# Three small transfers of an mLSTM and expert kernel issued by ScalarE instead of SyncE

## What was changed

The three transfers leave SyncE's stream, where they stood between the loads of step 4 and the output gates of chunk 2, with their two waits. The same transfers, with the same waits and the same semaphore, are issued by ScalarE after its output gate of step 1, ahead of its decays for step 3.

```diff
@@ SyncE @@
             load_queries(4)
             load_values(4)
-            sp.wait_ge(cum_clear, 1)
-            sp.wait_ge(late_parts, 1)
-            for part in range(3):
-                sp.dma_start(cum3[32 * part:32 * part + 2 * H, EARLY:NC], l_parts[:, part]).then_inc(late_cum_in, 16)
             load_output_gates(2)
             load_mlp_piece(1)
@@ ScalarE @@
+            def late_sums():
+
+                act.wait_ge(cum_clear, 1)
+                act.wait_ge(late_parts, 1)
+                for part in range(3):
+                    act.dma_start(cum3[32 * part:32 * part + 2 * H, EARLY:NC], l_parts[:, part]).then_inc(late_cum_in, 16)
+
             def output_gates(n):
@@ ScalarE, step(n) @@
                 output_gates(n)
+                if n == 1:
+                    late_sums()
```

## The program it belongs to

```python
# attention, for each position t
m_new = max(f_gate[t] + m, i_gate[t])
f_stab, i_stab = exp(f_gate[t] + m - m_new), exp(i_gate[t] - m_new)
C = f_stab * C + i_stab * outer(v[t], k[t])      # D x D per head
n = f_stab * n + i_stab * k[t]
y[t] = sigmoid(o_gate[t]) * (C @ q[t]) / max(abs(n . q[t]), 1)
# MLP on x of 1536 x 320, inner width 1536
x = ((x @ w_a) * (x @ w_b)) @ w_out
# four experts, inner width 1024; p is normalised over the experts
out = sum over e of p[:, e] * (relu(x @ w1[e]) @ w2[e])
```

## The kernel as it stood

| what | value |
|---|---|
| time, median of 3 runs | 601.79 us (599.25 to 602.24) |
| the profiled execution: its own time | 600.08 us |
| the profiled execution: span | 598.0 us |
| TensorE matmuls busy | 589.8 us (99%) |
| TensorE weight loads busy | 545.3 us (91%) |
| VectorE busy | 207.3 us (35%) |
| ScalarE busy | 156.2 us (26%) |
| GpSimd busy | 198.8 us (33%) |
| granted TensorE clock | 1.0 of full speed |
| SyncE's one wait for the late sums | 2.5 us |

### One profiled run, no edit

One profiled execution on the slowest core, in us unless ns is written; L12 is line 12 of the kernel. 1 busy time (PEld: TensorE's weight loads), 2 busy tenths in 40 slices (PEclk: granted clock), 3 DMA queues, 4 the chain that ended last, 5 costly groups with the idle time before them and its releaser, 6 DMA issues.

```text
span 598.0 us, 14619 instructions
## 1 busy us (share of the span) xinstructions
PE 589.8 (99%) x6339; PEld 545.3 (91%) x6339; DVE 207.3 (35%) x392; ACT 156.2 (26%) x356; POOL 198.8 (33%) x200
## 2 busy tenths in 40 slices
PE   8999999999999999999999999999999999999997
PEld 5787788888999999989999999999999999999996
DVE  8676544255313422242313132322313231313232
ACT  6887531223212322132111111211111211111120
POOL 7878899984000000038500068200285000000000
PEclk9999999999999999999999999999999999999999
DMA  7986323231000000003200013100031000001011
GB/s 203 275 242 163 98 81 94 70 102 58 1 1 2 1 1 1 1 19 98 81 1 2 1 54 107 36 1 2 12 103 47 1 1 2 2 1 46 1 45 45
DMA packets 19932, 31.46 MB, mean 53 GB/s; under 512 B 3456, under 2 KB 12736, under 8 KB 19872
## 3 DMA queue, kind: packets, MB, share of 16 engines
q1 hardware_dynamic: 19840, 30.51, 17.7%
q10 hardware_dynamic: 32, 0.05, 0.0%
HBM read 28.43 MB, written 1.97 MB: 51 GB/s over the span
## 4 chain that ended last, share of the span: by engine, by line
PE 95%; DVE 2%; DMA 1%; issue 1%; ACT 0%; SPq 0%; DVEq 0%; POOL 0%; ACTq 0%; POOLq 0%
PE bank L706 46%; PE bank L873 28%; PE bank L771 11%; PE bank L522 2%; PE bank L571 2%; PE bank L679 1%; PE bank L510 1%; PE bank L601 1%; DMA cum<-l_parts 1%; PE bank L555 1%; PE bank L651 1%; PE bank L493 1%; PE bank L541 0%; DMA g_f<-gates 0%; PE bank L587 0%
## 5 line engine op out<-in xcount | busy, mean ns | idle before, releaser
L706 PE MATMUL bank<-xx,wab 64*128 64x512 f32 x1740 | 221.3, 387 | 0.0
L706 PEld LDWEIGHTS bank<-xx,wab 64*128 64x128 f32 x1740 | 186.4, 184 | 13.6 <-issue 0.2
L348 POOL TENSOR_TENSOR wab<-raw,zeros 128x768 fp32r<-128x768 f32 (+2 forms) x32 | 40.4, 1262 | 186.0 <-PE bank L771 121.7
L706 PE MATMUL bank<-xx,ex 64*128 64x512 f32 x720 | 89.5, 388 | 0.0
L706 PEld LDWEIGHTS bank<-xx,ex 64*128 64x128 f32 x720 | 73.6, 184 | 5.7 <-ACT prod L1030 0.2
L1323 DVE SCALAR_TENSOR_TENSOR more<-bank,more 128x512 fp32r<-128x512 f32 x48 | 30.9, 686 | 111.7 <-ACT more L1086 111.7
L771 PE MATMUL bank<-act_h,wout 64*128 64x512 f32 x360 | 69.3, 386 | 0.0
L1086 ACT ACTIVATE act_h<-bank 128x512 fp32r<-128x512 f32 x48 | 26.1, 597 | 153.5 <-PE bank L706 153.5
L1256 DVE TENSOR_TENSOR prod<-prod,bank 128x512 f32<-128x512 f32 x36 | 24.7, 687 | 107.7 <-ACT prod L1030 107.1
L1323 DVE SCALAR_TENSOR_TENSOR act_l<-bank,act_h 128x512 fp32r<-128x512 f32 x48 | 30.9, 686 | 75.2 <-ACT act_h L1086 75.2
L1086 ACT ACTIVATE more<-bank 128x512 fp32r<-128x512 f32 x48 | 26.1, 596 | 118.0 <-PE bank L706 115.6
(11 more groups left out here) (130 smaller groups left out, 653.3 us busy)
## 6 DMA issues: line engine op xcount, KB each, us to landing
raw<-w SPq DMA_DIRECT2D x16, 320.0 KB, 3.0
raw<-w SPq DMA_DIRECT2D x16, 256.0 KB, 2.6
nat_s<-nat SPq DMA_DIRECT2D x12, 324.0 KB, 8.1
qk_s<-qk SPq DMA_DIRECT2D x24, 160.0 KB
raw<-w SPq DMA_DIRECT2D x16, 128.0 KB, 2.6
tok<-o_gate SPq DMA_DIRECT2D x6, 320.0 KB, 8.1
raw<-w_out SPq DMA_DIRECT2D x6, 320.0 KB, 3.8
raw<-w_a SPq DMA_DIRECT2D x4, 384.0 KB, 4.7
```

Of the source, the lines that this page charges most:

```text
L348: nc.gpsimd.tensor_tensor(hi, src, zero, ALU.add).then_inc(piece_hi, 1)
L706: return nc.tensor.matmul(psums[m][:, :], w[m][n][HALVES[r]], x[lo][k][HALVES[r]], start=start, stop=stop, skip_group_check=True)
```

## Measured

The edit cost 0.99% of the run time.

The changed kernel takes 606.46 us (median of 6 runs, 605.72 to 606.88) against 602.01 us for the kernel before (598.54 to 603.80): a ratio of 1.0099, 95% interval 1.0076 to 1.0121. It is slower by 1.0%, and the prediction (601.4 us, 599.2 to 602.8) missed it. The profiled executions have spans of 604.8 and 598.0 us. The one of before is among its quicker executions, so the traces differ by more (6.8 us) than the medians do (4.5 us).

The account below looks back on a forecast made before the run. TensorE, busy 99% of the span, was taken as the bound; removing its 0.72 us stall, less the delay through ScalarE's decays, leaves about 0.25 us of gain: 601.4 us, range 599.2 to 602.8.

Parts of the forecast that it names:

- The step that failed: Loads that SyncE issues earlier were said to lie off the path, since TensorE has no other transfer wait there.
- The landing: Late chunks' sums on ScalarE's queue land at 22 to 23 us, ahead of TensorE being ready at 23.2; the stall goes.
- The way to be slower: ScalarE's transfers share the same backlog, 5.3 us from third issue: TensorE starts 1.3 us later, kernel 603.1 us; slower 0.04.
- The ceiling of the gain: TensorE's wait for the late chunks' sums before step 4's exponents: 0.72 us, 0.12% of the time, caps any direct gain.
- The price on ScalarE: ScalarE's eight decays for step 3 move 1.95 us later, to 20.5 through 22.7, because it issues the three transfers.
- the predicted 0.47 us of delay: Behind ScalarE's later decays and VectorE's products, the decayed queries are ready at 24.75 instead of 24.28 us.

## Review

### Why the prediction was wrong

**The main cause.** SyncE's wait for the late sums had kept its next loads behind the three small transfers that TensorE needs next: the gates of chunk 2 (320 KB) and weight piece 1 (384 KB), 704 KB together, and behind them step 5's loads (644 KB). With the wait gone the 704 KB went out almost 5 us earlier, ahead of all three small transfers, and step 5's loads 2 us earlier, ahead of the third. Its flight grew from 5.31 to 8.16 us. TensorE waited 4.09 instead of 0.72 us, and the granted clock fell to 0.50 until almost 37 us, which cost another 4.11 us. Holding the loads back, with the transfers still on ScalarE's queue, brought the flight to 5.36 us, the wait to 1.29 us and the kernel to 600.88 us, against 601.94 us for the kernel before: no slowdown is left. Putting only the 704 KB ahead of SyncE's own transfers, in the kernel before, made the flight 7.45 us in its slowest execution and the median 603.93 us, 2.0 of the 4.5 us.

**The step that failed: loads issued earlier were called off the path.** The prediction argued that loads which SyncE issues earlier cost nothing, since TensorE has no other transfer to wait for there. That holds for the loads' own landing, but not for what they do to the transfers behind them. In the changed kernel the DMA engines moved 323 GB/s from 15 to 20 us and 258 GB/s from 20 to 25 us; at those rates 704 KB are 2.2 to 2.8 us of work (estimate). With these 704 KB alone ahead the flight was 2.1 us longer (7.45 against 5.31 us), and in the changed kernel, with step 5's loads ahead as well, 2.9 us (8.16).

**A queue of one's own was taken for a way past the backlog.** The landing was estimated at 22 to 23 us from the one earlier transfer on ScalarE's queue, 48 KB in 2.2 us. That transfer was issued at 0.75 us, where the DMA engines moved 23 GB/s until 2 us, against 292 GB/s from 15 to 20 us, and said nothing of a queue beside a backlog: with the loads ahead the last of the three landed near 27.8 us, and even with the loads held back it took 5.36 us. The Trainium skill, "DMA: Bandwidth & Descriptors", section "Issuing engines are not separate DMA queues", says that transfers started by different engines run on the same 16 DMA engines and interleave, so that a second issuer saves only issue time. By it a queue of their own gives the small transfers no engines of their own, and the traces agree: 5.36 us on ScalarE's queue and 5.31 us on SyncE's, with the same loads issued beside them.

**The way to be slower was seen, and priced too low.** The prediction's one way to be slower was that ScalarE's transfers share the backlog. It was given a chance of 0.04 and worked out as the old flight of 5.3 us from a later issue: TensorE's start 1.3 us later, 603.1 us. It should have asked what the backlog would be once SyncE is free. Nor did it count the clock: no term of the sum stood for it. The changed kernel had a wait of 4.09 us, and its six executions all show a mean granted clock of 0.990 to 0.992. With 18 extra matmuls in the wait the transfers were as late, the clock stayed at 1.0 and the kernel took 602.24 us, 4.2 us less than the 606.46 us without them. The Trainium skill, "TensorE: Matmul & The Clock Gate", Part 1, says that the throttled clock is the default and that activity releases it; the trace agrees, with 0.50 behind the idle stretch and 1.00 where matmuls filled it.

**What was right, or too dear.** The ceiling of the gain, 0.72 us, is what the trace of before shows, and it could not have shown in a spread of 5 us; no run removed that wait, and the execution was one at full clock. The price on ScalarE, decays 1.95 us later for the three issues, was put too high. ScalarE's first transfer was issued at 18.24 us, while its copies still ran to 18.74, and its decays began at 20.32 instead of 18.52 us; with the 0.51 us by which this execution lags from ahead of the change, that is 1.3 us later and not 1.95. The decayed queries began at 24.11 instead of 23.60 us, no more than the same lag: the predicted 0.47 us of delay did not come.

**What stays open.** Whether the number of the loads or their bytes matters was not told apart, nor which of them weighs more. No run put step 5's loads alone ahead, so their share in the 2.5 us by which the changed kernel is slower than the one with the 704 KB alone ahead is not shown. How the engines shared out their turns between the two queues was not settled either.

### What to carry to other kernels

A wait in the stream of an issuing engine also orders what comes behind it. Before it is taken out, list the bytes that will go out earlier and ask which small transfer with a reader close by they will now be ahead of; another engine's queue did not lift it past them here. Where TensorE has to wait all the same, price the clock behind the wait as well as the wait: in the traces here the clock cost more, 4.11 us against 3.37 us of longer wait, and matmuls of no use in the wait took the low clock away.

### What the runs showed of the hardware

The kernel before does not always keep the clock either: of its 25 runs beside the experiments only 9 show a mean granted clock of 0.999 or 1.000 (median 600.5 us), and the other 16 show 0.994 to 0.997 (median 602.3 us). The two groups overlap (598.37 to 602.16 us and 600.96 to 603.53 us), so that the clock makes the whole difference is not shown. The profiled execution is of the first kind, so the trace gave no hint of it. Against that first kind the kernel with the filled wait, 602.24 us at 0.998 to 1.000, is 1.7 us slower: with the clock kept, the longer wait costs about that much at the end (estimate from the two medians).

The clock fell to 0.50 behind a wait of 2.85 us in one trace and of 4.09 us in another, and stayed at 1.0 behind waits of 0.72 and 1.29 us. With the 704 KB ahead of SyncE's own three transfers, executions of one and the same kernel ended anywhere from 0.990 to 1.000 in mean clock and from 601.31 to 606.87 us.
